# Turning gathered rows in an expert stage: sixteen partition-quarter transposes replaced by sixteen copies and one transpose

**Trace summary.** The page is one execution under the profiler, slowest core; times in us unless marked ns, Lnnn a source line. Parts: engine busy times, 40 slices in busy tenths (PEclk is TensorE's granted clock), DMA queues, the critical chain, the costliest instruction groups (busy, mean ns, idle before and its releaser), DMA issues. The chain is left out here.

```text
span 1561.7 us, 29935 instructions
## 1 busy us (share of the span) xinstructions
PE 1481.9 (95%) x7918; PEld 1270.4 (81%) x7919; DVE 1057.2 (68%) x2206; ACT 619.6 (40%) x1295; POOL 497.9 (32%) x653
## 2 busy tenths in 40 slices
PE   7999999999899999999999999997888889898996
PEld 6999999999888888888888888886677667677775
DVE  5688888888627466374664746357878777777772
ACT  5687878787512212122112221342333333332231
POOL 6666667676510202022020220302222222222221
PEclk9999999999899999999999999999999999999999
DMA  7354434445320211202022020655666566653441
GB/s 252 114 139 105 102 106 107 107 107 158 91 62 1 81 27 55 67 13 81 14 67 66 15 81 1 152 141 179 193 193 200 198 184 190 191 164 124 132 132 56
DMA packets 111242, 173.49 MB, mean 111 GB/s; under 512 B 52976, under 2 KB 72176, under 8 KB 106978
## 3 DMA queue, kind: packets, MB, share of 16 engines
q1 hardware_dynamic: 103618, 152.82, 33.3%
q0 software_dynamic: 7584, 20.17, 4.1%
HBM read 123.66 MB, written 50.34 MB: 111 GB/s over the span
## 5 line engine op out<-in xcount | busy, mean ns | idle before, releaser
L167 PE MATMUL bank<-big,xs 128*128 (+1 forms) x2100 | 510.7, 403 | 61.9 <-DVE xs L1519 50.2
L167 PEld LDWEIGHTS bank<-big,xs 128*128 128x128 f32 x2100 | 405.7, 195 | 162.4 <-issue 77.8
L167 PE MATMUL bank<-xs,big 128*128 128x512 f32 x1728 | 398.5, 392 | 2.7 <-PEq L216 2.7
L167 PEld LDWEIGHTS bank<-xs,big 128*128 128x128 f32 x1728 | 325.6, 189 | 70.8 <-issue 3.1
L167 PE MATMUL bank<-big 128*128 128x512 f32 (+1 forms) x1632 | 326.6, 349 | 2.0 <-POOL big L306 1.4
L167 PEld LDWEIGHTS bank<-big 128*128 128x128 f32 (+1 forms) x1632 | 256.4, 165 | 36.2 <-POOL big L306 1.7
L1440 DVE TENSOR_TENSOR arena<-arena,bank 128x512 f32<-128x512 f32 x72 | 49.4, 687 | 245.5 <-PE bank L167 245.5
L1482 DVE STREAM_TRANSPOSE xturn<-arena 32x128 f32<-32x128 f32 x576 | 174.5, 303 | 16.3 <-DMA arena<-rows_scratch,idg 4.2
L1051 POOL TENSOR_TENSOR arena<-arena 128x512 f32<-128x512 f32 x32 | 40.0, 1265 | 441.5 <-DMA arena<-rec_scratch 441.4
L1365 DVE CUSTOM_DVE_ANT_0 arena<-arena 128x512 f32<-128x512 f32 x256 | 159.5, 688 | 15.0 <-ACT arena L1212 14.2
L1192 ACT COPY arena<-bank 128x512 f32<-128x512 f32 x72 | 42.4, 589 | 308.8 <-PE bank L167 308.8
(11 more groups left out here) (186 smaller groups left out, 1363.4 us busy)
## 6 DMA issues: line engine op xcount, KB each, us to landing
arena<-we SPq DMA_DIRECT2D x32, 1024.0 KB, 11.7
h_scratch<-arena SPq DMA_DIRECT2D x37, 512.0 KB
arena<-h_scratch SPq DMA_DIRECT2D x148, 128.0 KB
kqraw<-kq SPq DMA_DIRECT2D x32, 576.0 KB, 3.8
rows_scratch<-arena SPq DMA_DIRECT2D x36, 256.5 KB
xT_scratch<-arena SPq DMA_DIRECT2D x32, 288.0 KB
arena<-v SPq DMA_DIRECT2D x64, 128.0 KB, 2.4
arena<-xT_scratch SPq DMA_DIRECT2D x8, 1024.0 KB, 5.5
```

The source lines that it names most:

```text
L167: ins = nc.tensor.matmul(out, left[a], right[b], start=first and n == 0, stop=last and n == 2)
```

**Timings so far.**

| | before |
|---|---|
| median of 3 runs | 1560.71 us |
| the profiled execution: its own time / its span | 1563.42 us / 1561.7 us |
| PE busy | 1481.9 us (95%) |
| DVE busy | 1057.2 us (68%) |
| ACT busy | 619.6 us (40%) |
| POOL busy | 497.9 us (32%) |
| DVE L1482 (the sixteen transposes), x576 | 174.5 us, 303 ns each |
| idle of PE before matmuls of the expert stage, ended by DVE L1519 | 50.2 us |
| share of the chain that ended last: DVE L1482 | 9% |

**Task.**

```python
def _moe2_ref(x, w_gate, w1, w2):      # x: 4608 x 512
    logits = x @ w_gate
    expert_idx = np.argmax(logits, axis=1)
    ...
    for e in range(E):                 # E = 8
        mask = expert_idx == e
        xe = x[mask]
        h = np.maximum(xe @ w1[e], 0.0)    # w1[e]: 512 x 1024
        ye = h @ w2[e]                     # w2[e]: 1024 x 512
        out[mask] = gate_w[mask, None] * ye
```

**Patch.** Sixteen copies of 32 partitions by 128 elements bring the gathered rows to other partition quarters: ScalarE does eight of them (shifts 2 and 3), VectorE eight (shifts 0 and 1). They write a new buffer `xq`; one VectorE transpose of 128 partitions by 512 elements then writes `xturn`. Both buffers lie over parts of `xs`, and the old `xturn` buffer goes. ScalarE's copies stand behind its gate copy in the loop, and the last but one tile is taken out of ScalarE's loop. The next gather waits for the copies, not for the transposes.

```diff
--- before.py
+++ after.py
@@ -107,6 +107,8 @@
     over("qeraw", [2, RP], big_at + (RING * CW + ab_at) * 4)
     over("xraw", [2, DC * BT], xs_at)
     over("hturn", [FF], xs_at + (DC * BT + DM) * 4)
+    over("xq", [DM], xs_at + (DM + FF) * 4)
+    over("xturn", [DM], xs_at + (DC * BT + DM + FF) * 4)
     over("filler", [XW], xs_at)
     over("htlast", [2, FF // 2], arena_at + (SLOTS * CW + FF) * 4, F32R)
 
@@ -129,7 +131,7 @@
                         ("cum", (BQ + 1) * E, F32), ("rt", 4 * BQ * E, F32), ("lg", BQ * E, F32), ("rq", 6 * BQ, F32),
                         ("slot", BQ, U32), ("tokf", BQ, F32),
                         ("ids0f", FIRST, F32), ("ids0", FIRST, U32), ("pad", 2, F32),
-                        ("xturn", DM, F32), ("idall", E * TPE + 4, U32), ("idg", 1, U32), ("ids", 1, U32),
+                        ("idall", E * TPE + 4, U32), ("idg", 1, U32), ("ids", 1, U32),
                         ("gate", 1, F32), ("gnext", 1, F32), ("tabf", 5 * GMAX, F32), ("tab", 5 * GMAX, I32),
                         ("thr", E * TPE, F32), ("gi", GMAX * E, F32), ("nte", 4 * E, F32),
                         ("lowtri", E * E, F32)):
@@ -847,6 +849,7 @@
         gate_set, relu_done = sem("s3_gate_set"), [sem(f"s3_relu_done{h}") for h in range(2)]
         h_turned, gate_saved = sem("s3_h_turned"), sem("s3_gate_saved")
         x_turned = sem("s3_x_turned")
+        act_moved, dve_moved = sem("s3_act_moved"), sem("s3_dve_moved")
         h_stored, hq_in = sem("s3_h_stored"), sem("s3_hq_in")
         last_hi, last_lo, last_mm = sem("s3_last_hi"), sem("s3_last_lo"), sem("s3_last_mm")
         last_sb, last_out = sem("s3_last_sb"), sem("s3_last_out")
@@ -940,6 +943,14 @@
                 body(i, True)
             body(NB - 1, False)
 
+        def move(copy, shift, done):
+
+            by_token = xg[:, 0:DM].rearrange("p (c a j) -> p a c j", c=DC, a=P // Q)
+            by_block = m["xq"].rearrange("p (b c j) -> p b c j", b=P // Q, c=DC)
+            for b in range(P // Q):
+                a = (b + shift) % (P // Q)
+                copy(by_block[a * Q:(a + 1) * Q, b], by_token[b * Q:(b + 1) * Q, a]).then_inc(done, 1)
+
         def has_before(i):
 
             return not (isinstance(i, int) and i == 0)
@@ -1096,7 +1107,8 @@
                     keep_gate(g - 1)
                     ids_of(g)
                     pool.wait_ge(gate_saved, g)
-                    pool.wait_ge(x_turned, g)
+                    pool.wait_ge(act_moved, 8 * g - 32)
+                    pool.wait_ge(dve_moved, 8 * g - 32)
                 gather_rows(g)
 
             def scatter(g):
@@ -1241,7 +1253,14 @@
             def turned_rows_high(g):
                 act.wait_ge(x_turned, g + 1)
                 act.wait_ge(h_mm, 2 * g)
-                act.copy(m["xt"][:, 0], m["xturn"][:]).then_inc(xt_hi, 1)
+                act.copy(m["xt"][:, 0], m["xturn"]).then_inc(xt_hi, 1)
+
+            def act_moves(g):
+
+                act.wait_ge(x_turned, g)
+                act.wait_ge(gathered, 16 * g + 16)
+                for shift in (2, 3):
+                    move(act.copy, shift, act_moved)
 
             def next_gate(g):
                 for h in range(2):
@@ -1297,6 +1316,7 @@
                 relu_stored(g)
                 turned_rows_high(g + 1)
                 next_gate(g + 1)
+                act_moves(g + 2)
                 turned_h_high(g - 1)
                 tile_chunks(act, g, weights)
 
@@ -1320,7 +1340,14 @@
             h_high(1)
             act.wait_ge(tabs, 2)
             act.wait_ge(row_tab, 1)
-            last = tiles(act, tile)
+            act_moves(FIRST + 1)
+            last = tiles(act, tile, 2)
+            last1 = last_of(act, 1)
+            relu_stored(last1)
+            turned_rows_high(last)
+            next_gate(last)
+            turned_h_high(last_of(act, 2))
+            tile_chunks(act, last1, weights)
             relu(last)
             last_high()
             turned_h_high(last_of(act, 1))
@@ -1473,19 +1500,20 @@
 
             def turn_rows(g):
 
+                dve.wait_ge(x_turned, g)
+                dve.wait_ge(gathered, 16 * g + 16)
+                for shift in (0, 1):
+                    move(dve.tensor_copy, shift, dve_moved)
                 dve.wait_ge(xt_lo, g)
-                dve.wait_ge(gathered, 16 * g + 16)
-                by_token = xg[:, 0:DM].rearrange("p (c a j) -> p a c j", c=DC, a=P // Q)
-                by_row = m["xturn"][:].rearrange("p (c b i) -> p b c i", c=DC, b=P // Q)
-                for a in range(P // Q):
-                    for b in range(P // Q):
-                        last = dve.transpose(by_row[a * Q:(a + 1) * Q, b], by_token[b * Q:(b + 1) * Q, a])
-                last.then_inc(x_turned, 1)
+                dve.wait_ge(dve_moved, 8 * g - 24)
+                dve.wait_ge(act_moved, 8 * g - 24)
+                dve.transpose(m["xturn"].rearrange("p (c b j) -> p c b j", c=DC, b=P // Q),
+                              m["xq"].rearrange("p (b c i) -> p c b i", b=P // Q, c=DC)).then_inc(x_turned, 1)
 
             def turned_rows_low(g):
                 dve.wait_ge(xt_hi, g + 1)
                 dve.wait_ge(h_mm, 2 * g)
-                dve.tensor_tensor(m["xt"][:, 1], m["xturn"][:], m["xt"][:, 0].bitcast(F32), ALU.subtract
+                dve.tensor_tensor(m["xt"][:, 1], m["xturn"], m["xt"][:, 0].bitcast(F32), ALU.subtract
                                   ).then_inc(xt_lo, 1)
 
             def result(g):
```

**Predicted.** VectorE's loop was taken to bound the tiles from 1067 to 1435 us until TensorE binds at 11.36 us; 27 x (13.49 - 11.6) = 51 us less gave 1510 us, range 1498 to 1532.

**After the run.** The kernel now needs 4.2% less time.

The kernel after takes 1496.47 us (median of 4 runs, 1495.49 to 1497.32), the kernel before in the same comparison 1561.95 us: ratio 0.9582, 95% interval 0.9566 to 0.9599, so 65.5 us less. A second comparison on the chip gave 1495.86 us and 0.9579 (0.9567 to 0.9592). The forecast was 1510 us, in a range of 1498 to 1532; the time lies 1.5 us under it.

A forecast was written before the change was run, and what follows sets the result against it.

The forecast's parts named there:

- Where VectorE's time went: In the expert-tile loop, eight VectorE copies and one turn, with waits, take 2.9 us where sixteen transposes took 5.06 us.
- TensorE's floor: TensorE's own period per tile, from 169 matmuls in 40 us where no weight chunk is split: 11.36 us for 48.
- VectorE's new loop: VectorE's closed loop over tiles from about 1067 to 1435 us falls from 13.49 to about 11.3 us.
- The 0.24 us for seams: Two closing loops cost something where they meet; with closer transfers, the period was taken as 11.6 us, not 11.36.
- Tiles without a weight chunk: The tiles after 1435 us go by TensorE and stay as they were.
- Transfers come closer together: Transfers crowd in the shortened tile loop; together with seams, the reason for a period of 11.6 us.
- 27 tiles x 1.89 us = 51 us: Tiles at the long period, 368/13.49 = 27, each going from 13.49 to 11.6 us: 51 us less in all.

**Why the prediction was right in kind and too small in size.**

**Where VectorE's time went: right.** The forecast was that the loop over expert tiles went by VectorE's sixteen transposes and that a copy of 32x128 costs 0.22 to 0.28 us there. Measured: VectorE's eight copies took 1.96 us, ScalarE's eight 2.54 us beside them, and the one transpose of 128x512 0.71 us; from the start of this work to the turn of the hidden rows pass 2.71 us in place of 5.09. This is the main cause of the 65.5 us: the period of 25 tiles with a weight chunk fell from 13.48 to 10.88 us, which is 65.0 us between two profiled executions. Twelve transposes in place of sixteen, in the old kernel, took the period to 12.31 us; that VectorE's loop set it is shown. With all sixteen copies on VectorE the kernel took 1543.64 us, so most of the gain is ScalarE's share.

**TensorE's floor: the step that failed.** The prediction counted 169 matmuls in 40 us of a stretch without weight chunks and took 40 x 48/169 = 11.36 us for TensorE's own period, the level at which the gain must stop. It is 10.88 us. The stretch was itself held by a loop of ScalarE and VectorE that went through the same sixteen transposes: ReLU, cast, low part, transposes, turn and cast of the hidden rows, and ReLU again, 11.37 us with no wait for TensorE in it. With twelve transposes in the old kernel that stretch ran at 10.88 us, and with the copies left out of the new one altogether the steady period was still 10.88 us. The rows to read it from were there: 48 matmuls in one unbroken piece took 11.15 us by the profile (from 1268.57 us), whose last matmul's end is modelled, and 12 took 3.02 us (from 1033.67 us), so 36 more take 8.13 us, 0.226 us each, 10.84 us for 48. The Trainium skill (Perfetto Trace Analysis, Identifying the Most-Contended Engine) warns that matmul busy time is a poor measure of how close TensorE is to its limit and names two others, the share of peak arithmetic and the busy share of the weight loads. The traces agree: in the stretch taken for the floor TensorE's busy time was 39.15 of 40 us, but its weight loads were busy for 31.23 us, against 33.14 us where it truly is full.

**VectorE's new loop: 11.3 us forecast, 10.8 us measured.** With a second transpose of 128x512 added to VectorE's work, which shifted it by 0.64 us, the period became 11.45 us; both that and the run with a wait put back, below, leave 10.8 us for the loop itself. Of the 0.5 us, 0.2 are the turn (2.71 us for 2.9) and 0.22 are a wait that was not costed: VectorE used to wait for its own low part of the rows ahead of the transposes, and now waits for it behind the copies, when it is long over. With this wait alone put back ahead of the copies they began 0.22 us later behind the low part, and the period became 11.00 us. The edit's text showed this.

**The 0.24 us for seams: not there.** The forecast put the period at 11.6 us, 0.24 above the 11.36 of its higher loop, since two loops that close were to cost something where they meet. Two loops of 10.8 and 10.88 us ran at 10.88 us flat for some twenty tiles.

**Tiles without a weight chunk, forecast to stay as they were: wrong.** They went from 11.37 to 10.88 us, 3.4 us in all, for the same reason as the floor.

**Ahead of the loop: left out.** The first two turns of gathered rows stand on the path to the loop's first turn of hidden rows, with a gather between them that starts when the first is done. That stretch became 5.6 us shorter (4.3 us in a second profiled execution), and the forecast had nothing for it.

**What took some back.** "Transfers come closer together" was right and of the right size, as something in a few tiles and not a tax on all: 7.5 us more than before in tiles that wait (5.1 us in a second profiled execution). The forecast had 27 x 0.24 = 6.5 us for this and the seams together; since the seams cost nothing, that the size fits is luck. In the longest of them SyncE waited 5.1 us between two weight loads, because the kernel has each load wait until the one before has landed, and the store of the hidden rows stood behind them in SyncE's program. When ScalarE issued that store, the kernel lost another 8 to 10 us, to 1485.94 us, and the waits of ScalarE for weight loads fell from 11.3 to 2.0 us; in the kernel before, the same edit gave 2.0 us. Whether the place in the program or the other DMA queue does it stays open.

So 27 tiles x 1.89 us = 51 us should have been 25 tiles x 2.60 us = 65.0, less 7.5, with 5.6 and 3.4 us beside it. The floor of 11.36 us had ruled out what came. It was not alone: the lower end of the range stands for a period of about 11.17 us. The forecast's own sum, without the seams, gives about 1503 us with the floor right and VectorE's loop still at 11.3 us, and about 1503 us again with the loop right and the floor still at 11.36 us. These are estimates. Mending one of the two errors would have changed little: the higher of two loops counts, and both were put near 11.3 us. That 27 tiles were counted where 25 had the long period went the other way, by about 4 us.

**What to carry to other kernels.**

A stretch in which one engine looks full is no measure of that engine's limit until every other loop through it has been added up; take the cost per instruction from an unbroken run of that engine instead. When many small operations shuffle data between partition quarters, plain copies that two engines can share and one full-width operation may beat a special operation that only one engine has. When a period shrinks, look again at transfers whose issue waits its turn behind others: what had 2 us of effect at 13.5 us a tile had 8 to 10 us at 10.9. And before an issue that looks long is put down to the hardware, read the waits that stand in the program between it and the next.

**What the runs showed of the hardware.**

A copy of 32 partitions by 128 float32 elements took 0.219 us on VectorE and 0.296 us on ScalarE, and VectorE's transpose of the same shape 0.303 us; a transpose of 128 partitions by 512 took 0.711 us and one by 1024 took 1.245 us. The number of partitions seems to have been free: the two full-width sizes put an element at 1.04 ns and the rest at 0.18 us, from which the estimate for 128 partitions by 128 elements is 0.31 us, and 32 partitions by 128 took 0.303. The Trainium skill (VectorE: DVE Perf Modes, The TRN2 errata — SBUF-src ops pay a fixed extra latency per instruction) puts a ScalarE operation within SBUF at 224 cycles and, with no faster mode, one per element, at 1.2 GHz, from which the estimate is 352 cycles or 0.293 us; the trace has 0.296.

It cost nothing that a copy wrote to another partition quarter than it read: with every copy written to the quarter that it reads, one took 0.217 us against 0.219 on VectorE, and 0.296 on ScalarE either way.

VectorE's small transposes, each of which reads another quarter than the one before (the quarter written changes with every fourth), were 0.303 us long and 0.316 us apart, while behind a full-width transpose the next full-width operation began 0.08 us before it had ended (1.25 us long, 1.17 us apart). The Trainium skill (VectorE: DVE Perf Modes, Two Vector instructions with no wait between them) says that an instruction whose input or output starts on another quarter than the last one's is held until all before it have finished. The trace agrees, though no run changed the order of the quarters alone.

The issue of a 1 MB load took SyncE 0.37 us. When the hidden rows' store (512 KB a tile) was issued by ScalarE and not by SyncE, where it stood behind weight loads and their waits, the kernel became 8 to 10 us shorter. The Trainium skill (DMA: Bandwidth & Descriptors, Issuing engines are not separate DMA queues) says that starting transfers from several engines only saves the sequencer's time to start them and that this is usually small. Here 0.37 to 0.39 us an issue are small indeed, and yet 8 to 10 us of 1496 were won, with the waits in SyncE's program and the DMA queue both changed.
